# Seven-product MLP kernel: one block sum gets a buffer of its own, and the second batch's square root and centring change place

### What does this kernel compute?

```python
def _moe2_ref(x, g_ln, w_ch1, w_ch2):
    mu = np.mean(x, axis=-1, keepdims=True)
    var = np.mean((x - mu) ** 2, axis=-1, keepdims=True)
    xn = (x - mu) / np.sqrt(var + 1e-06) * g_ln
    ch = np.maximum(xn @ w_ch1, 0.0) @ w_ch2
    return (x + ch).astype(np.float32)
```

### Which lines change?

The sum of block 21 goes into a new tile `c21`, at the place that `xn1_3` had; `xn1[3]` now shares the home of `xn1[0]`. The copy to `p1` in unit g waits for `c21_done` of the unit before instead of `h2_done`. The write of `u2` on VectorE gets the `h2_done` wait. The square root of batch 1 moves on ScalarE from just after the copy to `p1` in unit 2 to after the second high part of unit 1. On VectorE the reciprocal and the first three centrings come before the first `u2` of unit 2 instead of after it, and the last three centrings move from unit 2 to unit 3, where the first of them waits for the first four transposes of the batch.

```diff
--- before.py
+++ after.py
@@ -166,9 +166,11 @@
         h2[1] = at("h2_1", [P, 2, 2, S], F32R, HG_AT)
         xn0 = at("xn0", [P, T, DM], F32, WIO_AT)
         xn1 = [at("xn1_0", [P, DM], F32, HG_AT + 2 * 2 * S * 4), at("xn1_1", [P, DM], F32), at("xn1_2", [P, DM], F32),
-               at("xn1_3", [P, DM], F32, XT_AT + 7 * HALF * 2 * 4),
                at("xn1_4", [P, DM], F32, XT_AT + XT_B + SLOT_B),
                at("xn1_5", [P, DM], F32, WIO_AT + 5 * COMBO_B)]
+        xn1.insert(3, xn1[0])
+        c21 = at("c21", [P, HALF], F32, XT_AT + 7 * HALF * 2 * 4)
+        assert place[0] <= XT_AT + XT_B
         assert HG_AT + 2 * 2 * S * 4 + 3 * DM * 4 <= EARLY_AT
 
         two = [psum2(f"two{i}") for i in range(4)]
@@ -296,7 +298,7 @@
 
         def h2_src(g, k):
 
-            return (ps_h[g % 2][:, 0:HALF], u3[:], p1[:], u2[:])[k]
+            return (ps_h[g % 2][:, 0:HALF], u3[:], c21[:], u2[:])[k]
 
         def a_raw(i, k):
 
@@ -742,6 +744,10 @@
                     dve.wait_ge(h_ready, 2 * (KF + 3))
                 else:
                     dve.wait_ge(tile_proj, T * 2 * KF)
+                    if i == 3:
+
+
+                        dve.wait_ge(xt_ready, NSLOT + KD)
                 n = T * b + i
                 nc.vector.tensor_scalar(xn_home(b, i), y[:, n], mv[:, n, 0:1], rstd[:, n:n + 1],
                                         ALU.subtract, ALU.mult).then_inc(xn_done, 1)
@@ -802,15 +808,17 @@
             dve.wait_ge(hg_done, 2 * KF)
             for g in range(NU):
                 a, b = ps_h[g % 2][:, 0:HALF], ps_h[1 - g % 2][:, 0:HALF]
-                dve.wait_ge(p1_done, g + 1)
-                dve.wait_ge(prod_done, NPROD * g + 2)
-                nc.vector.tensor_tensor(u2[:], b, p1[:], ALU.add).then_inc(u2_done, 1)
                 if g == 2:
                     inverse_std(1)
                     dve.wait_ge(rstd_done, 2)
                     for i in range(3):
                         centre(1, i)
-                elif g == NFP + 1:
+                dve.wait_ge(p1_done, g + 1)
+                if g >= 1:
+                    dve.wait_ge(h2_done, 4 * g)
+                dve.wait_ge(prod_done, NPROD * g + 2)
+                nc.vector.tensor_tensor(u2[:], b, p1[:], ALU.add).then_inc(u2_done, 1)
+                if g == NFP + 1:
                     add_out(5)
                 h2_low(g, 0)
                 if g == 1:
@@ -835,7 +843,7 @@
                 if g == 1:
                     for i in range(4, T):
                         stats(T + i)
-                elif g == 2:
+                elif g == 3:
                     for i in range(3, T):
                         centre(1, i)
                 elif g == 6:
@@ -847,7 +855,7 @@
                     for n in range(2, 5):
                         add_out(n)
                 dve.wait_ge(prod_done, NPROD * g + 6)
-                nc.vector.tensor_tensor(p1[:], b, p1[:], ALU.add).then_inc(c21_done, 1)
+                nc.vector.tensor_tensor(c21[:], b, p1[:], ALU.add).then_inc(c21_done, 1)
                 dve.wait_ge(prod_done, NPROD * g + 7)
                 dve.wait_ge(u2_done, g + 1)
                 nc.vector.tensor_tensor(u2[:], a, u2[:], ALU.add).then_inc(c12_done, 1)
@@ -1069,12 +1077,10 @@
                 act.wait_ge(prod_done, NPROD * g + 1)
                 if g >= 1:
 
-                    act.wait_ge(h2_done, 4 * g)
+                    act.wait_ge(c21_done, g)
                 nc.scalar.copy(p1[:], a[:, 0:HALF]).then_inc(p1_done, 1)
                 if g == 0:
                     copy_y(T)
-                elif g == 2:
-                    root(1)
                 h2_high(g, 0)
                 if g == 0:
                     for n in range(T + 1, T + 4):
@@ -1093,6 +1099,8 @@
                 if g == 0:
                     for n in range(T + 4, NTT):
                         copy_y(n)
+                elif g == 1:
+                    root(1)
                 elif g == NFP - 1:
                     combo_high(1, 3)
                     combo_high(1, 4)
```

### What does the profiler show before the change?

One profiled execution on the slowest core, in us unless ns is written; L12 is line 12 of the kernel. 1 busy time (PEld: TensorE's weight loads), 2 busy tenths in 40 slices (PEclk: granted clock), 3 DMA queues, 4 the chain that ended last, 5 costly groups with the idle time before them and its releaser, 6 DMA issues.

```text
span 495.6 us, 7971 instructions
## 1 busy us (share of the span) xinstructions
PE 473.4 (96%) x2807; PEld 416.3 (84%) x2807; DVE 287.6 (58%) x620; ACT 213.3 (43%) x516; POOL 263.4 (53%) x409
## 2 busy tenths in 40 slices
PE   7989999999999999999989999999999999999997
PEld 7866777898989898889878888888888888888885
DVE  6499987588656796894657233465562333233333
ACT  3878988833334666435233341323410331233110
POOL 3447788899702200067968667870014478777200
PEclk9999999999999999999999999999999999999999
DMA  9999982222000200001212102210020112211003
GB/s 224 219 240 201 217 203 62 65 66 75 11 0 1 85 1 1 0 0 48 78 47 86 52 34 86 85 64 22 2 106 22 47 39 85 86 48 39 0 1 127
DMA packets 62116, 35.63 MB, mean 72 GB/s; under 512 B 48065, under 2 KB 55005, under 8 KB 61789
## 3 DMA queue, kind: packets, MB, share of 16 engines
q1 hardware_dynamic: 60508, 34.72, 25.6%
q10 hardware_dynamic: 1568, 0.39, 0.4%
HBM read 31.08 MB, written 3.15 MB: 69 GB/s over the span
## 4 chain that ended last, share of the span: by engine, by line
PE 81%; DVE 6%; issue 5%; ACT 3%; POOL 3%; DVEq 0%; POOLq 0%; ACTq 0%
PE two L1376 9%; PE two L1377 9%; PE two L1375 9%; PE two L1352 6%; PE two L1355 6%; PE two L1354 6%; PE two L1215 5%; PE two L1217 5%; PE two L1216 5%; PE two L1283 4%; PE two L1282 4%; PE two L1281 4%; PE two L1167 4%; DVE h L771 3%; PE two L1156 2%
## 5 line engine op out<-in xcount | busy, mean ns | idle before, releaser
L1352 PE MATMUL two<-combo,wa 128*128 128x384 f32 x224 | 77.0, 344 | 9.1 <-ACT p L1073 9.1
L1355 PE MATMUL two<-combo,wa 128*128 128x384 f32 x224 | 75.6, 337 | 0.0
L1376 PE MATMUL two<-wv,h 128*128 128x512 f32 x192 | 75.3, 392 | 0.0
L1354 PE MATMUL two<-combo,wa 128*128 128x384 f32 x224 | 75.3, 336 | 0.0
L1377 PE MATMUL two<-wv,h 128*128 128x512 f32 x192 | 75.3, 392 | 0.0
L1375 PE MATMUL two<-wv,h 128*128 128x512 f32 x192 | 75.1, 391 | 0.0
L546 POOL TENSOR_TENSOR asum<-wst 128x256 f32<-128x256 f32 x26 | 22.6, 871 | 96.6 <-PE two L1217 50.2
L575 POOL TENSOR_TENSOR wa<-wst,wa 128x256 fp32r<-128x256 f32 x39 | 29.2, 778 | 52.6 <-ACT wa L1005 52.6
L1352 PEld LDWEIGHTS two<-combo,wa 128*128 128x128 f32 x224 | 42.0, 188 | 15.1 <-issue 14.0
L540 POOL TENSOR_TENSOR wa<-asum,wa 128x256 fp32r<-128x256 f32 x52 | 44.0, 846 | 4.3
L509 POOL TENSOR_SCALAR pn<-ex,rinv 128x120 f32<-128x120 f32 x96 | 33.2, 365 | 23.9 <-DVE rinv L645 23.9
(11 more groups left out here) (116 smaller groups left out, 1032.6 us busy)
## 6 DMA issues: line engine op xcount, KB each, us to landing
wst<-in_moe_w_ch SPq DMA_DIRECT2D x26, 512.0 KB, 3.3
vW<-in_v SPq DMA_DIRECT2D x16, 240.0 KB
kn<-in_k SPq DMA_DIRECT2D x15, 192.0 KB, 3.9
qn<-in_q SPq DMA_DIRECT2D x15, 192.0 KB, 3.9
out<-y SPq DMA_DIRECT2D x11, 256.0 KB, 2.0
vblk<-in_v SPq DMA_DIRECT2D x3, 768.0 KB, 6.3
wst<-in_moe_w_in SPq DMA_DIRECT2D x8, 256.0 KB, 3.6
wst<-in_moe_w_out SPq DMA_DIRECT2D x8, 256.0 KB, 2.8
```

The costliest lines, as they stand in the source:

```text
L1352: nc.tensor.matmul(o, wk[:, 0, kk], ck[:, 0, kk], start=(first and kk == 0), stop=False, skip_group_check=True)
L1354: nc.tensor.matmul(o, wk[:, 0, kk], ck[:, 1, kk], start=False, stop=False, skip_group_check=True)
L1355: ins = nc.tensor.matmul(o, wk[:, 1, kk], ck[:, 0, kk], start=False, stop=(kk == 1), skip_group_check=True)
L1376: nc.tensor.matmul(o, hi, vl, start=False, stop=False, skip_group_check=True)
```

### How long did it take before?

| | |
|---|---|
| median of 3 runs | 497.97 us (497.27 to 499.62) |
| the profiled execution's own time | 497.33 us |
| span in its trace | 495.6 us, granted clock 1.00 |
| TensorE matmuls busy | 473.4 us (96%), the sixteen units from about 223 us on |
| VectorE / ScalarE / GpSimd busy | 287.6 / 213.3 / 263.4 us |
| share of the chain that ended last | PE 81%, DVE 6%, issue 5%, ACT 3%, POOL 3% |
| six matmuls of one product, from its first start to the next product's first start (302.67 to 303.73) | 1.06 us |
| TensorE's idle time ended by a transpose (L1299) that waited for L771 | one wait, 0.7 us |

### What was predicted before the run?

The prediction took TensorE to bound the sixteen units, its only recurring wait there being product 2's for the copy to p1. Sum: 498.0 - 12.6 (waits) + 1.0 (waits left) - 0.4 (unit 2) = 486.0 us, range 483.8 to 489.0.

### Faster or slower?

The kernel now needs 2.5% less time.

The changed kernel took 485.62 us (median of 4 runs, 485.36 to 486.32) where the kernel before took 498.25 us (497.27 to 499.62). The ratio is 0.9747, 95% interval 0.9721 to 0.9773. That is 12.6 us less against the 12.0 us that were forecast.

A forecast was written before the change was run, and what follows sets the result against it.

The forecast's parts named there:

- The wait is on the path in fifteen units, at 0.84 us each, and about 1 us of it stays: TensorE's product 2 waiting for the copy to p1: 0.61 + 0.16 + 0.07 us each, 12.6 us in all, 1 us left.
- Recorded idle time understates the loss: TensorE before product 2: 0.61 us recorded per wait, plus 0.16 us of matmul overlap and 0.07 us for a slow first matmul.
- What stays is in the first unit of the second batch: Unit 8: ScalarE has two combination copies ahead of the copy to p1, so 1 us of the waits was left in place.
- Hardly any slack behind the copy: Unit 5: copy ends about 304.50, product 2 could start about 304.65, and would start by itself at 304.77.
- VectorE's fourth low part and the sum `u2` behind it leave the path: VectorE in the units: low part and u2 fall off the path, as product 3 comes only after three tiles.
- The new order in unit 2 is worth 0.4 us: Unit 2: the transposes' 0.67 us wait shrinks, though the unit reaches them about 0.9 us sooner; 0.4 us counted.
- The last centrings cost the same in unit 3 as in unit 2: VectorE, units 2 and 3: moving the last centrings changes nothing in their cost; no term in the sum.
- The strongest way to the other side: No slack brings back product 2's wait; centrings delay product 3 in unit 2, product 0 of unit 4: 499.5 us; slower 0.02.

### Why was the prediction right?

The main cause: ScalarE's copy of the first product to `p1` no longer waits for VectorE's fourth low part of the unit before, and TensorE's third product no longer waits for the copy. With only that wait put back in the changed kernel, it took 498.38 us, against 498.93 us for the kernel before on the same chip and 485.62 us for the change. Idle time ahead of the products was 9.1 us before, 1.3 us after, and 9.7 us with the wait put back.

- **The wait is on the path in fifteen units, at 0.84 us each, and about 1 us of it stays.** Right. Net of what stays, the prediction had 11.6 us for it. From the start of ScalarE's first copy to `p1` to the start of its sixteenth the kernel took 246.85 us before and 234.66 us after. With the wait put back in all units it took 11.80 us more than the changed kernel, 0.84 us for each of the fourteen waits that the change had removed. With the wait in odd units only it took 6.88 us more, 0.86 us for each of eight. Counted to the start of the third product of the last unit, it is 0.83 us a wait in both.
- **Recorded idle time understates the loss.** Right, and it decided the size. The page counts 9.1 us, since idle time starts at the modelled end of a matmul of 0.34 us whose follower would have started 0.17 us after it. The prediction added that overlap and the slow first matmul (0.41 us) to each wait. Taken at its recorded 9.1 us, the forecast gain would have been 8.5 us and not 12.0 us. The fourteen waits that came back when the wait was put back are recorded at 0.62 us each and cost 0.83 to 0.84 us.
- **What stays is in the first unit of the second batch.** Right. One recorded wait of 1.02 us is left there, behind two combination copies of 0.82 us each on ScalarE, as it was before.
- **Hardly any slack behind the copy.** Right, and the gain hangs on it: the prediction had 0.12 us. In unit 5 the copy ended at 300.14 and the weight load of the third product started at 300.33, on time. How thin that is, the kernel with block 21 back in `p1` and a wait for the third low part showed: a copy that started 0.24 us late in unit 14 (446.49, 15.84 us after the one before it) made the two units around it 31.35 us long (462.00 - 430.65), where two undisturbed ones take 31.20 us. So only some 0.09 us of the 0.24 us were slack.
- **VectorE's fourth low part and the sum `u2` behind it leave the path.** Right. In unit 5 that low part ran to 300.82 and `u2` after it, and no wait is recorded ahead of a fourth product in the changed kernel.
- **The new order in unit 2 is worth 0.4 us.** Right in the net, wrong in the picture. The prediction had some of the stall of the transposes remain, because TensorE gets there sooner. None remained: the centrings ended at 254.21, the low part at 255.14, and the transposes started at 255.37 with no idle time. The centrings no longer hang on the copy of unit 2 there. With the root and the first centrings put back in the changed kernel, the stall returned at 0.37 us (0.67 us before) and the units took 0.43 us more. The 0.9 us by which TensorE was to come too early didn't add to the stall, as the copy, the root and the centrings came forward with it. So the two halves of the change hardly depend on each other: 11.80 and 0.43 us add up to the 12.19 us measured within 0.04 us.
- **The last centrings cost the same in unit 3 as in unit 2.** No run put this to the test. In the trace after the three centrings of unit 3 (278.57 to 281.45) run right up to the sum of block 21 (281.37), which the first product of unit 4 needs, and no wait is recorded ahead of that product. The one wait for such a sum, 0.2 us, is at 330.62, ahead of unit 7, where VectorE had two token sums of 2.05 and 0.96 us (L764) right before it.
- **The strongest way to the other side**, that the wait comes back at the same product because the chain has no slack, didn't happen. The copies of units 9 to 15 start 15.60 us apart, with no idle time before the third product.

What the prediction didn't separate is which part of "a home of its own" pays. With block 21 kept in `p1` and the copy waiting for the third low part only, the kernel took 488.29 us, and its units 1.23 us more than the changed kernel's. Most of the cost before was a wait for one low part too many, and the extra 1.5 KB per partition bought the last tenth.

The Trainium skill, "ScalarE: Activation LUTs", section "What ACT_TABLE_LOAD costs", puts a table load at about 1283 ns. This case's trace agrees, with 1.28 us before the square root. The section adds a drain of about 1380 ns to every switch to another set, and the trace shows none: with the root back in unit 2, the load ran from 252.62 to 253.90, and the square root started at 253.91. In unit 1 the load fell into time in which ScalarE was idle.

### What carries over to other kernels?

When an engine's wait repeats in every stage, ask which reader it really protects against: a semaphore that counts four blocks, waited on for all four, may guard a buffer that only the third reads, and the finer count may give most of what a second buffer gives. Price such a wait on TensorE by the distance between matmul starts, not by recorded idle time (here 0.84 us against 0.62 us). A second buffer still pays where the last reader's time varies, and work that isn't urgent (a table load, a normalisation) belongs in a stretch in which its engine is idle, not between two steps of the chain.

### What did the runs show of the hardware?

The same VectorE instruction, the third low part with two SBUF inputs, took from 0.55 us to 1.12 us in the kernel with the finer wait. Ahead of the copy of unit 4, at 285.98, a GpSimd tensor-tensor had started 0.03 us before it and ran to 286.69; the low part ended 0.41 us after that, at 287.10. Ahead of the copy of unit 12 the order was the other way round: the low part had started first, and took 0.55 us, while the GpSimd operation that began 0.14 us later took 1.00 us where others like it took 0.74 us:

```profile
414.42 0.55 DVE L775 SCALAR_TENSOR_TENSOR h<-p,h 128x384 fp32r<-128x384 f32 x1
...
414.56 1.00 POOL L546 TENSOR_TENSOR asum<-wst 128x256 f32<-128x256 f32 x1
```

So whoever came second was held up while the first still ran, for a little less than that: the low part by 0.57 us of 0.71 us, the GpSimd operation by 0.26 us of 0.41 us. The six traces say the same of the other low parts. With no GpSimd instruction beside them, those with two SBUF inputs took 0.55 to 0.56 us, fifteen in each kernel; every longer one, up to 1.65 us, had a GpSimd instruction running when it started. The first low part of each unit, which takes one of its inputs from PSUM, took 0.54 to 0.56 us in all 96 cases, with GpSimd busy beside it or not. The Trainium skill, "SBUF — State Buffer", section "SBUF: two separate sides", says that VectorE (with two SBUF inputs) and a GpSimd operation that reads SBUF take a shared pair of ports as an exclusive lock for the whole instruction, and that the later one is blocked. The rows agree with it. No run here took the GpSimd work away, so that it stretches the low parts is read from these rows and not tested. It would be the reason why the cost of the old wait varied (0.6 to 1.0 us in units 10 to 15) and why a home of its own was worth 1.2 us beyond the finer wait.
